# Causal decay attention with two MLP layers: epsilon added to the row sums by a tensor_reduce, one reciprocal and one spread per pair of heads, last query block scored as 288 + 288 keys

## The edit

Each row sum now has a neighbour in memory that holds epsilon, written once at the start by two memsets; the epsilon add of a head becomes a `tensor_reduce` over the two. The reciprocal and the spread are done once for a pair of heads, over 10 sums, instead of once for each head; the spread writes 640 elements per partition where each of the two wrote 320, and sits after step 4 of the next pair (the first head's own spread, after step 9, is gone). The 576 keys of a head's last block are scored as 288 + 288 columns in two banks instead of 512 + 64, and `decay` reads them as a two-part access pattern.

```diff
-        sums = [place(f"sums{p}", [P, 8], F32, a) for p in range(2)]
+        sums = [place(f"sums{p}", [P, 8, 2], F32, a) for p in range(2)]
+        def score_parts(i):
+            w = width(i)
+            return [(0, w)] if w <= 512 else [(0, HALF), (HALF, S)]
...
-                                     accum_out=sums[hh][:, i:i + 1]).then_inc(exp_done, 1)
+                                     accum_out=sums[hh][:, i, 0:1]).then_inc(exp_done, 1)
...
+            def spread_rinv(hp):
+                act.wait_ge(rinv_done, hp + 1)
+                if not (isinstance(hp, int) and hp == 0):
+                    act.wait_ge(rinv_row, hp)
+                nc.scalar.activation(rinv_wide[:], rinv[:, :, 0:QB].rearrange("p h i -> p i h").unsqueeze(3).to_broadcast(
+                    [P, QB, 2, D]), ACT.Copy).then_inc(rinv_spread, 1)
...
                     if k == 4 and not first:
-                        spread_rinv(hp - 1, 1)
-                    if k == 9:
-                        spread_rinv(hp, 0)
+                        spread_rinv(hp - 1)
...
+            for p in range(2):
+                nc.vector.memset(sums[p][:], SUM_EPS).then_inc(dve_consts, 1)
...
+            def by_part(t, i):
+                if len(score_parts(i)) == 1:
+                    return t[:, 0:width(i)]
+                return t[:, 0:S].rearrange("p (a b) -> p a b", a=2)
...
-                src = bank[:, b, c:c + w] if w <= 512 else bank[:, b:b + 2, :].rearrange("p a b -> p (a b)")[:, 0:w]
+                src = bank[:, b, c:c + w] if len(parts) == 1 else bank[:, b:b + 2, 0:HALF]
...
-                    nc.vector.tensor_scalar(sums_e[:, 0:QB], sums[hh][:, 0:QB], SUM_EPS, None, ALU.add
-                                            ).then_inc(rinv_step, 1)
-                else:
-                    dve.wait_ge(rinv_step, 2 * g + 1)
-                    if not (isinstance(hp, int) and hp == 0):
-                        dve.wait_ge(rinv_spread, g - 1)
-                    nc.vector.reciprocal(rinv[:, hh, 0:QB], sums_e[:, 0:QB]).then_inc(rinv_step, 1)
+                nc.vector.tensor_reduce(sums_e[:, hh, 0:QB], sums[hh][:, 0:QB, :], AX.X, ALU.add).then_inc(sum_done, 1)
+            def reciprocal(hp):
+                dve.wait_ge(sum_done, 2 * hp + 2)
+                if not (isinstance(hp, int) and hp == 0):
+                    dve.wait_ge(rinv_spread, hp)
+                nc.vector.reciprocal(rinv[:, :, 0:QB], sums_e[:, :, 0:QB]).then_inc(rinv_done, 1)
...
-                    if i >= 3:
-                        reciprocal(hp, hh, i - 3)
+                    if i == 3:
+                        add_eps(hp, hh)
+                    if k == STEPS - 1:
+                        reciprocal(hp)
...
-                for half in range(1 if w <= 512 else 2):
-                    c0, c1 = 512 * half, min(w, 512 * half + 512)
+                for part, (c0, c1) in enumerate(score_parts(i)):
                     diagonal = P * i < c1
```

More of the change, by code:

```diff
@@ L124, in mlp_attention_kernel @@
         negmax = place("negmax", [P, 16], F32, a)
-        sums = [place(f"sums{p}", [P, 8], F32, a) for p in range(2)]
-        sums_e = place("sums_e", [P, 8], F32, a)
+        sums = [place(f"sums{p}", [P, 8, 2], F32, a) for p in range(2)]
+        sums_e = place("sums_e", [P, 2, 8], F32, a)
         rinv = place("rinv", [P, 2, 8], F32, a)
@@ L196, in mlp_attention_kernel @@
         o_done = sem("o_done")
-        rinv_step = sem("rinv_step")
+        sum_done = sem("sum_done")
+        rinv_done = sem("rinv_done")
         rinv_spread = sem("rinv_spread")
@@ L526, in exp @@
                 if i == 0 and not (isinstance(hp, int) and hp == 0):
-                    act.wait_ge(rinv_step, 2 * g - 3)
+                    act.wait_ge(sum_done, g - 1)
                 w = width(i)
                 nc.scalar.activation(sc[i][:, 0:w], sc[i][:, 0:w], ACT.Exp, bias=negmax[:, k:k + 1], scale=-1.0,
-                                     accum_out=sums[hh][:, i:i + 1]).then_inc(exp_done, 1)
+                                     accum_out=sums[hh][:, i, 0:1]).then_inc(exp_done, 1)
             def upper(hp, k, first):
@@ L551, in chunk_hi @@
                 nc.scalar.activation(xh[p][:, k, :], xT[:, k, bass.ds(cn * CH, CH)], ACT.Copy).then_inc(xs_hi, 1)
[L554 to L557, removed]
+            def spread_rinv(hp):
+                act.wait_ge(rinv_done, hp + 1)
+                if not (isinstance(hp, int) and hp == 0):
                     act.wait_ge(rinv_row, hp)
-                nc.scalar.activation(rinv_wide[:, :, hh, :], rinv[:, hh, 0:QB].unsqueeze(2).to_broadcast([P, QB, D]),
-                                     ACT.Copy).then_inc(rinv_spread, 1)
+                nc.scalar.activation(rinv_wide[:], rinv[:, :, 0:QB].rearrange("p h i -> p i h").unsqueeze(3).to_broadcast(
+                    [P, QB, 2, D]), ACT.Copy).then_inc(rinv_spread, 1)
             def pair(hp, first, last):
@@ L585, in _ @@
             act.wait_ge(consts, 5)
+            act.wait_ge(dve_consts, 5)
             for k in range(AHEAD):
@@ L592, in _ @@
             pair(PAIRS - 1, False, True)
-            spread_rinv(PAIRS - 1, 1)
+            spread_rinv(PAIRS - 1)
             copy_low(PAIRS - 1, 0, 1)
@@ L719, in decay @@
                 b, c = score_bank(k), score_column(k)
-                src = bank[:, b, c:c + w] if w <= 512 else bank[:, b:b + 2, :].rearrange("p a b -> p (a b)")[:, 0:w]
+                parts = score_parts(i)
+                src = bank[:, b, c:c + w] if len(parts) == 1 else bank[:, b:b + 2, 0:HALF]
                 dve.wait_ge(sc_ready, s + 1)
@@ L728, in decay @@
                 dve.sem_inc(waited)
-                nc.vector.tensor_tensor_reduce(sc[i][:, 0:w], src, dec[hh][:, 0:w], -(D ** -0.5), 3e38,
+                nc.vector.tensor_tensor_reduce(by_part(sc[i], i), src, by_part(dec[hh], i), -(D ** -0.5), 3e38,
                                                ALU.add, ALU.min, negmax[:, k:k + 1]).then_inc(sc_read, 1)
@@ L751, in chunk_lo, with add_eps @@
                                         ALU.subtract).then_inc(xs_lo, 1)
-            def reciprocal(hp, hh, part):
+            def add_eps(hp, hh):
                 g = 2 * hp + hh
-                if part == 0:
-                    dve.wait_ge(exp_done, QB * g + QB)
-                    nc.vector.tensor_scalar(sums_e[:, 0:QB], sums[hh][:, 0:QB], SUM_EPS, None, ALU.add
-                                            ).then_inc(rinv_step, 1)
-                else:
-                    dve.wait_ge(rinv_step, 2 * g + 1)
-                    if not (isinstance(hp, int) and hp == 0):
-                        dve.wait_ge(rinv_spread, g - 1)
-                    nc.vector.reciprocal(rinv[:, hh, 0:QB], sums_e[:, 0:QB]).then_inc(rinv_step, 1)
+                dve.wait_ge(exp_done, QB * g + QB)
+                nc.vector.tensor_reduce(sums_e[:, hh, 0:QB], sums[hh][:, 0:QB, :], AX.X, ALU.add).then_inc(sum_done, 1)
[4 more added lines that the diff above has]
+                nc.vector.reciprocal(rinv[:, :, 0:QB], sums_e[:, :, 0:QB]).then_inc(rinv_done, 1)
             def normalise(hp, pair_offset):
@@ L942, in scores @@
                 w = width(i)
-                for half in range(1 if w <= 512 else 2):
-                    c0, c1 = 512 * half, min(w, 512 * half + 512)
+                for part, (c0, c1) in enumerate(score_parts(i)):
                     diagonal = P * i < c1
-                    o = bank[:, b + half, at:at + c1 - c0]
+                    o = bank[:, b + part, at:at + c1 - c0]
                     mm(o, lhs, k_hh[hh][:, c0:c1], start=True, stop=False)
@@ L949, in scores @@
                         d0 = P * i - c0
-                        mm(bank[:, b + half, at + d0:at + c1 - c0], identb[:], maskb[:, 0:c1 - c0 - d0], start=False, stop=False)
+                        mm(bank[:, b + part, at + d0:at + c1 - c0], identb[:], maskb[:, 0:c1 - c0 - d0], start=False, stop=False)
                     last = mm(o, lhs, k_ll[hh][:, c0:c1], start=False, stop=True)
@@ L968, in turn_rinv @@
             def turn_rinv(hp):
-                pe.wait_ge(rinv_spread, 2 * hp + 2)
+                pe.wait_ge(rinv_spread, hp + 1)
                 for i in range(QB):
@@ L1020, in _ @@
             pe.wait_ge(consts, 5)
-            pe.wait_ge(dve_consts, 4)
+            pe.wait_ge(dve_consts, 6)
             for k in range(AHEAD):
```

## The program it belongs to

```python
scores = q @ k.T / sqrt(64)
cum = cumsum(log(clip(f, 1e-4, 1)))
scores = where(causal, -1e9, scores + cum[:, None] - cum[None, :])
attn = exp(scores - max(scores))
attn = attn / (sum(attn) + 1e-9)          # the epsilon and the division
out = attn @ v
```

## The kernel as it stood

| what | value |
|---|---|
| time, median of 3 executions (lowest to highest) | 876.64 us (874.1 to 877.09) |
| span of the profiled execution (the profile gives no other time for it) | 874.0 us |
| busy over the span: TensorE, VectorE, ScalarE, GpSimd | 844.0, 536.7, 384.4, 258.1 us |
| stretch 110 to 160 us, attention alone: TensorE, VectorE, ScalarE, GpSimd busy | 48.90, 44.63, 42.74, 38.69 of 50 us |
| chain that ended last, whole span | PE 89%, ACT 4%, DVE 3%, issue 2% |
| 60 to 330 us: epsilon add (L758), reciprocal (L764), spread (L559), mean of one | 540, 180, 462 ns |

### Profiler output for the unedited kernel

How to read it: one execution, slowest core, us unless ns; L and a number is a source line. 1 busy time by engine, 2 the same in 40 slices (tenths; PEclk the granted TensorE clock), 3 DMA queues, 4 the chain that set the end, 5 groups by cost and what they waited for, 6 DMA issues and landing times.

```text
span 874.0 us, 15873 instructions
## 1 busy us (share of the span) xinstructions
PE 844.0 (97%) x4928; PEld 766.6 (88%) x4928; DVE 536.7 (61%) x1224; ACT 384.4 (44%) x886; POOL 258.1 (30%) x272
## 2 busy tenths in 40 slices
PE   3999999999989999999999999999999999999997
PEld 2888878888889999999989999999997888888885
DVE  5788889898888654334334333433457766666663
ACT  3888888888831111112111111111126655555553
POOL 5678787777675300000000000000643110111100
PEclk9899999999999999999999999999999999999999
DMA  7666556556434310000000000000230000000000
GB/s 155 151 144 148 140 150 143 142 142 151 108 99 143 86 36 1 1 1 1 1 3 1 1 1 1 1 1 1 90 104 1 24 25 24 24 16 20 24 25 36
DMA packets 45255, 51.62 MB, mean 59 GB/s; under 512 B 22112, under 2 KB 30432, under 8 KB 45216
## 3 DMA queue, kind: packets, MB, share of 16 engines
q1 hardware_dynamic: 45216, 51.08, 22.1%
HBM read 46.28 MB, written 4.79 MB: 58 GB/s over the span
## 4 chain that ended last, share of the span: by engine, by line
PE 89%; ACT 4%; DVE 3%; issue 2%; POOL 0%; DMA 0%; ACTq 0%; DVEq 0%; POOLq 0%
PE bank L1051 23%; PE bank L1067 15%; PE bank L1103 11%; PE bank L1071 8%; PE bank L1127 8%; PE bank L997 7%; PE bank L964 5%; PE bank L1130 4%; PE bank L947 3%; PE bank L951 3%; PE bank L1115 2%; ACT sc L529 1%; ACT pth L538 1%; PE bank L975 1%; DVE ptl L735 1%
## 5 line engine op out<-in xcount | busy, mean ns | idle before, releaser
L605 ACT ACTIVATE slope_h<-bank 128x384 f32<-128x384 f32 x96 | 47.3, 492 | 329.5 <-PE bank L1051 329.5
L835 DVE TENSOR_TENSOR g<-bank,slope_h 128x384 f32<-128x384 f32 x96 | 53.5, 558 | 205.8 <-ACT slope_h L605 205.8
L1051 PE MATMUL bank<-xl,winh 128*128 128x384 f32 x384 | 128.6, 335 | 1.4 <-issue 1.4
L1051 PE MATMUL bank<-xh,winh 128*128 128x384 f32 x384 | 128.8, 335 | 0.7 <-issue 0.7
L1051 PE MATMUL bank<-xh,winl 128*128 128x384 f32 x384 | 128.5, 335 | 0.0
L1067 PE MATMUL bank<-gh,wouth 128*128 128x384 f32 x384 | 128.4, 334 | 0.0
L1067 PE MATMUL bank<-gh,woutl 128*128 128x384 f32 x384 | 128.3, 334 | 0.0
L529 ACT ACTIVATE sc<-sc,negmax 128x128 f32<-128x128 f32 (+4 forms) x160 | 95.7, 598 | 28.7 <-DVE negmax L729 28.5
L471 POOL TENSOR_SCALAR w2inh<-win_raw 128x512 fp32r<-128x512 f32 x8 | 5.5, 684 | 324.2 <-PE bank L1051 321.8
L729 DVE CUSTOM_DVE_ANT_0 sc<-bank,dec 128x128 f32<-128x128 f32 (+4 forms) x160 | 85.6, 536 | 17.4 <-PE bank L964 8.9
L735 DVE TENSOR_TENSOR ptl<-bank,pth 128x128 fp32r<-128x128 f32 (+4 forms) x160 | 76.5, 478 | 10.2 <-ACT pth L538 9.3
(11 more groups left out here) (104 smaller groups left out, 1790.4 us busy)
## 6 DMA issues: line engine op xcount, KB each, us to landing
qk_raw<-in_qkT SPq DMA_DIRECT2D x64, 288.0 KB, 4.2
dec<-cum_scratch SPq DMA_DIRECT2D x31, 288.0 KB, 3.3
win_raw<-in_w_in SPq DMA_DIRECT2D x24, 256.0 KB, 3.0
wout_raw<-in_w_out SPq DMA_DIRECT2D x18, 256.0 KB, 2.7
out_x<-o_t SPq DMA_DIRECT2D x18, 256.0 KB, 2.0
v_raw<-in_v SPq DMA_DIRECT2D x32, 128.0 KB, 3.0
w2out_raw<-in_w_out SPq DMA_DIRECT2D x4, 256.0 KB, 2.7
v_raw<-in_v SPq DMA_DIRECT2D x32, 16.0 KB, 2.6
```

Source lines behind the costliest of these rows:

```text
L1051: last = mm(o, w[:, n, k, :], x[:, k, :], start=(m == 0), stop=(m == len(passes) - 1))
```

## A guess before measuring

The prediction took TensorE to set attention's pace, with VectorE and ScalarE close behind. Terms of 2.4 and 2.2 us gave about 4.5 us less, of which 4 were counted: 872.7 us, range 868.5 to 876.5.

## On the chip

New time over old: 0.9894, so faster.

The kernel takes 867.33 us (median of 4 executions, 866.61 to 867.54) against 876.16 us (median of 4, 874.1 to 877.09): a ratio of 0.9894 with a 95% interval of 0.9875 to 0.9912, or 8.8 us less. A gain of over 0.5% had been given a chance of 0.42, less than the 0.50 for a time within 0.5%.

What follows compares the result with a forecast made beforehand.

Steps and rivals of the forecast that it cites:

- That the add waits for GpSimd, and that a reduce would not: First head's epsilon add: its 1.00 us was taken as a wait for GpSimd's operation, which a reduce would not share.
- VectorE's saving of about 0.9 us a pair: VectorE per pair: twice the 0.36 us between 540 and 180 ns, plus one reciprocal.
- reaches TensorE only as a gap of 0.14 us: Delay behind the epsilon add: ScalarE held 1.00 us, TensorE only 0.14; 0.15 us allowed per pair, times 16: 2.4 us.
- except for short gaps: Attention's chain of waits: claimed to stay on TensorE, busy 48.90 of 50 us, apart from short gaps.
- The last block's scores: Last block's scores on the chain: 0.73 us to become some 0.66, saving 0.07 twice per pair, 16 pairs: 2.2 us.
- One reciprocal and one spread in place of two: Per pair: one reciprocal less on VectorE; ScalarE trades two 0.47 us spreads for one of about 0.7, off the path.
- The longer spread as a reason to end slower: Spread before step 8's exponential: if not absorbed, transposes some 0.25 us later per pair, 4 us more, about 881 us; slower 0.08.

## Review

### Why the prediction was too cautious

The main cause of the measured outcome: in 14 of the 16 pairs of heads VectorE's epsilon add (a `tensor_scalar` over five numbers, 0.17 us of work) waited about 0.83 us for a GpSimd subtraction, and TensorE lost 0.63 us a pair by it. With the add alone turned into a `tensor_reduce` the kernel went from 876.53 to 867.58 us; with the add alone put back into the changed kernel it took 876.94 us. 14 times 0.63 us is 8.8 us, as much as the whole measured gain.

- That the add waits for GpSimd, and that a reduce would not: right. The add took 0.99 us or more where the subtraction lay over it and ended about 0.03 us after it; the reduce takes 0.16 us under the same subtraction; and with the subtraction cut to 8 columns the unchanged add took 168 ns and the kernel 868.24 us. The Trainium skill, page "SBUF — State Buffer", section "Who interferes with whom", gives the rule: VectorE and GpSimd share a pair of ports that one of them holds for a whole instruction; `tensor_scalar` can need the pair, `tensor_reduce` on this chip never does. The traces agree in the times; the ports themselves no run here shows.
- VectorE's saving of about 0.9 us a pair: close. The add's mean fell from 540 to 160 ns, twice a pair, and one reciprocal fell away.
- The delay "reaches TensorE only as a gap of 0.14 us": this step failed, and it was the largest term, 2.4 us for a true 8.8. The gap is only the time in which the chain showed nothing running. Behind the wait the transpose came 0.42 us after the product ahead of it instead of 0.11, and the next product 0.31 us after the transpose instead of 0.08. That is 0.54 us at this place, 0.63 with smaller losses elsewhere in the pair, nearly all of it booked as busy. Why the product behind the transpose is late too, no run shows.
- That the chain of waits stays on TensorE "except for short gaps": not so. In the kernel before it had left TensorE from 150.00 to 154.35 us for ScalarE and VectorE, and those 4.35 us ended in VectorE's second operation behind the delayed add. Beside an engine that is 98% busy it was the way through VectorE that set the pace. A plain extra operation of 0.82 us put into VectorE at that place, with no wait for GpSimd, took the changed kernel from 867.33 to 876.05 us. The chain alone does not settle it: with the add put back into the changed kernel it stayed on TensorE over the same stretch, and the pair was 14.20 us all the same.
- The size that should have stood in the sum is the delay less the slack. In the changed kernel delays of 0.33, 0.73 and 0.83 us, from start to start of VectorE's operations (the last is the add itself), cost 0.20, 0.59 and 0.70 us a pair, so VectorE's slack there is 0.13 to 0.14 us. With 512 + 64 keys TensorE's own pair is 0.07 us longer, and the slack about 0.21 us; the add's 0.85 us in the kernel before, less that, comes to within 0.01 us of the 0.63 us that was lost.
- The last block's scores, 0.07 us a block and 2.2 us in all: half of it. With 512 + 64 keys put back the pair takes 13.57 us instead of 13.50, so 0.07 us a pair, about 1.1 us in all; the medians differ by 0.8 us (868.17 against 867.33), within the spread of the runs. And it is only to be had when the add does not wait: with the add put back beside 288 + 288 keys the pair was 14.20 us, the same as before.
- One reciprocal and one spread in place of two: nothing, as forecast. With 512 + 64 keys and no add that waits, the pair takes 13.57 us with two of each and with one of each.
- The longer spread as a reason to end slower: it took 0.73 us, and no exponential waited for it; the idle time of 1.00 us that stood behind the old one was the shadow of the add.

### What to carry to other kernels

A small operation whose duration has two values, one of them six times the other, is waiting for something; look for the operation of another engine that ends when it does, and change the kind of operation or the moment rather than its size. What a late engine costs TensorE is not the gap in the chain but the distance between starts of the same products in a stalled and an unstalled step, since products whose records overlap in the unstalled step follow one another in the stalled one, and both are booked as busy. Whether a second engine sets the pace is told neither by busy shares nor by the chain alone, but by a delay that is put in: here the pair less the delay was the same number, about 13.36 us, in four kernels, so that a delay counts in full beyond a small slack. Measure a delay from start to start, not by the busy time of the operation that makes it.

### What was not expected of the hardware

A `tensor_scalar` over five numbers per partition was held 0.83 us by another engine's operation and was booked as 1.00 us of busy VectorE, with no idle time and no releaser named. Two TensorE products behind a wait cost about 0.4 us more than the visible gap: 0.54 us from start to start for a gap of 0.14. An operation of 0.82 us on VectorE delayed the next one by only 0.73 us. And a block of 576 columns takes as long on the chain in two products of 288 and 288 columns as in 512 and 64 (0.74 and 0.73 us); what the even split saves, 0.07 us a pair, appears only in the transpose behind it.
